# Retention and two gated layers on one core: another form of the gate, a third place for products, other orders at the ends

### What does this kernel compute?

```python
# retention: q, k, v of (4, 8, 768, 64)
state = gamma * state + einsum('bhd,bhe->bhde', k[t], v[t])
y[t] = scale * einsum('bhd,bhde->bhe', q[t], state)
x = y.transpose(0, 2, 1, 3).reshape(3072, 512)
# first layer, w_in 512x2048, w_out 2048x512
h = x @ w_in
g = where(h >= 1, h, where(h <= -1, 0, (h + 1) ** 2 / 4))
x = g @ w_out
# second layer, w1, w2 512x1024, w3 1024x1024, w_out 1024x512
h = ((x @ w1) * (x @ w2)) @ w3
return h @ w_out
```

### What does the change do?

The gate was made as max(min(u, 1)·u, h) for blocks C11 and C12, with u = relu(h/2 + 1/2) from ScalarE, and as max of h and the square of a twice clipped u for C22 and C21, with three activations. Now every block has two activations, u and its square, and one VectorE operation, min(max(h, 1), u²). The buffer of the second layer's products has three places instead of two, and the waits count by three. The order of some calls changes in the last batch of the up-projection, at its last unit, and at the first unit of the second layer.

```diff
-        p_buf = sb("p_buf", Z + 36864, [P, 2, 3, TB])
+        p_buf = sb("p_buf", Z + 36864, [P, 3, 3, TB])
...
                 # load_raw2, b == 1
-                        for s in range(2):
+                        for quad in range(LAST - 2, LAST + 1):
                             for half_ in range(2):
-                                sp.wait_ge(p_stored[s][half_], 16 * (LAST + 1) // 2)
+                                sp.wait_ge(p_stored[quad % 3][half_], 16 * (quad // 3 + 1))
...
-                    sp.wait_ge(p_stored[block // 2][block % 2], 16 * (4 * b + 2 * e + 2))
+                    for quad in range(QUADS * b + 4 * e + block // 2, QUADS * b + 4 * e + 4, 2):
+                        sp.wait_ge(p_stored[quad % 3][block % 2], 16 * (quad // 3 + 1))
...
             # ScalarE: relu(c, n)
-                nc.scalar.activation(dst, src, ACT.Relu, bias=half[:, 0:1], scale=0.5
-                                     ).then_inc(relu_done[c] if c in squared else clipped[c], 1)
-                if c in clipped:
-
-                    act.wait_ge(clipped[c], 2 * n + 1)
-                    nc.scalar.activation(dst, dst, ACT.Relu, bias=half[:, 1:2], scale=-1.0).then_inc(clipped[c], 1)
-                    act.wait_ge(clipped[c], 2 * n + 2)
-                    nc.scalar.activation(dst, dst, ACT.Square, bias=half[:, 1:2], scale=-1.0).then_inc(relu_done[c], 1)
+                nc.scalar.activation(dst, src, ACT.Relu, bias=half[:, 0:1], scale=0.5).then_inc(raised[c], 1)
+                act.wait_ge(raised[c], n + 1)
+                nc.scalar.activation(dst, dst, ACT.Square, bias=half[:, 1:2]).then_inc(relu_done[c], 1)
...
             # snap2(c, n)
-                if n >= 2 and c == C22:
-                    act.wait_ge(p_done[1], n - 1)
-                elif n >= 2:
-                    act.wait_ge(p_stored[n % 2][at], 16 * (n // 2))
+                if n >= 3 and c == C22:
+                    act.wait_ge(p_done[1], n - 2)
+                elif n >= 3:
+                    act.wait_ge(p_stored[n % 3][at], 16 * (n // 3))
...
                 # ScalarE, n == LAST
                     relu(C12, n - 1)
-                    relu(C11, n)
                     snap(C12, n)
                     down_high(dn, 0)
                     snap(C22, n)
                     down_high(dn, 1)
+                    relu(C11, n)
                     unit_high(STAGED_UNIT - 2)
...
                 # ScalarE, b > 0 and q == 1
                     relu(C11, n)
+                    if b == BATCH - 1:
+                        snap(C11, n + 1)
                     relu(C21, n - 1)
-                    snap(C11, n + 1)
+                    if b < BATCH - 1:
+                        snap(C11, n + 1)
                     relu(C22, n)
...
                 # ScalarE, the other units
                 if n > 0:
                     relu(C12, n - 1)
+                if b == BATCH - 1:
+                    snap(C12, n)
                 relu(C11, n)
                 if b < BATCH - 1 and 2 <= q <= CPB:
                     decay_state(CPB * (b + 1) + q - 2)
-                snap(C12, n)
+                if b < BATCH - 1:
+                    snap(C12, n)
                 snap(C22, n)
...
             # VectorE: gate(c, n)
                 dve.wait_ge(relu_done[c], n + 1)
-                if c in squared:
-                    nc.vector.scalar_tensor_tensor(out=u, in0=u, scalar=1.0, in1=u, op0=ALU.min,
-                                                   op1=ALU.mult).then_inc(squared[c], 1)
-                    dve.wait_ge(squared[c], n + 1)
-                nc.vector.tensor_tensor(dst, u, h, ALU.max).then_inc(gate_done[c], 1)
+                nc.vector.scalar_tensor_tensor(out=dst, in0=h, scalar=1.0, in1=square, op0=ALU.max,
+                                               op1=ALU.min).then_inc(gate_done[c], 1)
...
                 # VectorE, n == LAST
                     gate(C12, n - 1)
+                    add(C22, n)
                     down_low(dn, 0)
-                    add(C22, n)
                     add(C12, n)
+                    unit_low(STAGED_UNIT - 3)
                     down_low(dn, 1)
                     unit_low(STAGED_UNIT - 2)
...
                 # VectorE, b > 0 and q == 1
                     gate(C12, n - 1)
+                    if chunk is None:
+                        add(C22, n)
                     gate(C11, n)
...
-                add(C22, n)
+                if not (b == BATCH - 1 and q == 1):
+                    add(C22, n)
...
-                if LAST - 5 <= n:
+                if LAST - 5 <= n < LAST - 1:
                     unit_low(DOWN_UNIT + n - (LAST - 5))
...
                 # VectorE, second layer, after add2(C12, n)
+                if n == 0:
+
+                    unit_low(UP2_UNIT + 2)
+                    add2(C11, 1)
                 multiply(C12, n)
-                if n < LAST:
+                if 0 < n < LAST:
                     add2(C11, n + 1)
...
-                if n < 6:
+                if 0 < n < 6:
                     unit_low(UP2_UNIT + 2 + n)
```

More of the change, by code:

```diff
@@ L158, in retention_two_layers @@
         x1_stored = sems("x1_stored", 4)
-        p_stored = [sems(f"p_stored{s}_", 2) for s in range(2)]
+        p_stored = [sems(f"p_stored{s}_", 2) for s in range(3)]
         out_stored = sems("out_stored", 4)
@@ L196, in retention_two_layers @@
         relu_done = sems("relu_done", 4)
-        squared = {c: sem(f"squared{c}") for c in (C11, C12)}
-        clipped = {c: sem(f"clipped{c}") for c in (C22, C21)}
+        raised = sems("raised", 4)
         gate_done = sems("gate_done", 4)
@@ L435, in store_p @@
                 sp.wait_ge(p_done[half_], n + 1)
-                sp.dma_start(p_dram[b, 2 * (q % 2) + half_, q // 4, :, q // 2 % 2, :], p_buf[:, n % 2, half_, :]
-                             ).then_inc(p_stored[n % 2][half_], 16)
+                sp.dma_start(p_dram[b, 2 * (q % 2) + half_, q // 4, :, q // 2 % 2, :], p_buf[:, n % 3, half_, :]
+                             ).then_inc(p_stored[n % 3][half_], 16)
             def load_raw2(block, b):
@@ L992, in snap2 @@
                     act.wait_ge(dn.lo, 4 * len(DOWN))
-                if n >= 2 and c == C22:
-                    act.wait_ge(p_done[1], n - 1)
-                elif n >= 2:
-                    act.wait_ge(p_stored[n % 2][at], 16 * (n // 2))
+                if n >= 3 and c == C22:
+                    act.wait_ge(p_done[1], n - 2)
+                elif n >= 3:
+                    act.wait_ge(p_stored[n % 3][at], 16 * (n // 3))
                 act.wait_ge(up2_done[p], n + 1)
-                nc.scalar.copy(p_buf[:, n % 2, at, :], ps[:, bank, 0:TB]).then_inc(done, 1)
+                nc.scalar.copy(p_buf[:, n % 3, at, :], ps[:, bank, 0:TB]).then_inc(done, 1)
             act.dma_start(out2_at((out2_raw, w3_raw), 0, LO), w_out2_d[0]).then_inc(weights_loaded[0], 16)
@@ L1316, in gate @@
                 if c == C21:
-                    u, h = dst, ps[:, up_banks(n)[0], 0:TB]
+                    square, h = dst, ps[:, up_banks(n)[0], 0:TB]
                 else:
-                    u, h = u_buf[:, (3 * n + (C11, C22, C12).index(c)) % 2, :], dst
+                    square, h = u_buf[:, (3 * n + (C11, C22, C12).index(c)) % 2, :], dst
                 dve.wait_ge(relu_done[c], n + 1)
-                if c in squared:
-                    nc.vector.scalar_tensor_tensor(out=u, in0=u, scalar=1.0, in1=u, op0=ALU.min,
-                                                   op1=ALU.mult).then_inc(squared[c], 1)
-                    dve.wait_ge(squared[c], n + 1)
-                nc.vector.tensor_tensor(dst, u, h, ALU.max).then_inc(gate_done[c], 1)
+                nc.vector.scalar_tensor_tensor(out=dst, in0=h, scalar=1.0, in1=square, op0=ALU.max,
+                                               op1=ALU.min).then_inc(gate_done[c], 1)
             def down_sum(ph, x_no):
@@ L1421, in add2 @@
                 dve.wait_ge(snapped, n + 1)
-                block_ = p_buf[:, n % 2, at, :]
+                block_ = p_buf[:, n % 3, at, :]
                 nc.vector.tensor_tensor(block_, ps[:, bank, 0:TB], block_, ALU.add).then_inc(up2_added[c], 1)
@@ L1429, in multiply @@
                     dve.wait_ge(up2_added[C11], n + 1)
-                    a, other, done = p_buf[:, n % 2, 0, :], ps[:, up2_banks(n)[0], 0:TB], p_done[0]
+                    a, other, done = p_buf[:, n % 3, 0, :], ps[:, up2_banks(n)[0], 0:TB], p_done[0]
                 else:
@@ L1433, in multiply @@
                     dve.wait_ge(up2_added[C22], n + 1)
-                    a, other, done = p_buf[:, n % 2, 1, :], p_buf[:, n % 2, 2, :], p_done[1]
+                    a, other, done = p_buf[:, n % 3, 1, :], p_buf[:, n % 3, 2, :], p_done[1]
                 nc.vector.tensor_tensor(a, a, other, ALU.mult).then_inc(done, 1)
             nc.vector.memset(half[:, 0:1], 0.5)
-            nc.vector.memset(half[:, 1:2], 1.0)
+            nc.vector.memset(half[:, 1:2], 0.0)
```

### What does the profiler show before the change?

One profiled execution on the slowest core, in us unless ns is written; L12 is line 12 of the kernel. 1 busy time (PEld: TensorE's weight loads), 2 busy tenths in 40 slices (PEclk: granted clock), 3 DMA queues, 4 the chain that ended last, 5 costly groups with the idle time before them and its releaser, 6 DMA issues.

```text
span 967.7 us, 16412 instructions
## 1 busy us (share of the span) xinstructions
PE 953.0 (98%) x6322; PEld 913.2 (94%) x6322; DVE 724.4 (75%) x1011; ACT 519.9 (54%) x836; POOL 131.1 (14%) x140
## 2 busy tenths in 40 slices
PE   9999999999999999999999999999999999999998
PEld 7778889999999998999999999999999999999998
DVE  5688879678868889998769598877455463698874
ACT  4456768668667888644444445534123132455453
POOL 1644100010100443000000021530000003100000
PEclk9999999999999999999999999999999999999999
DMA  9836444653653594363352634431221115445331
GB/s 338 276 129 199 154 170 137 198 160 116 191 164 108 179 288 163 116 195 132 114 197 83 229 99 147 168 111 52 90 90 58 50 59 179 144 164 190 126 126 66
DMA packets 78638, 144.02 MB, mean 149 GB/s; under 512 B 7520, under 2 KB 47200, under 8 KB 78560
## 3 DMA queue, kind: packets, MB, share of 16 engines
q1 hardware_dynamic: 76752, 140.61, 43.2%
q10 hardware_dynamic: 1808, 2.36, 0.7%
HBM read 90.51 MB, written 52.43 MB: 148 GB/s over the span
## 4 chain that ended last, share of the span: by engine, by line
PE 75%; DVE 10%; DMA 7%; ACT 3%; issue 2%; POOL 0%; SPq 0%; ACTq 0%; DVEq 0%
PE ps L681 35%; PE ps L747 33%; DVE weights L1243 2%; PE ps L614 2%; DMA q_cols<-in_chunks 2%; PE ps L642 2%; DMA p_scratch<-p_buf 2%; PE ps L669 2%; DVE g_buf L1325 1%; DVE x_parts L1362 1%; DMA g_scratch<-g_last 1%; DVE u_buf L1322 1%; DMA raw_regions<-in_w_up 1%; DMA w_raw<-in_w 1%; PE ps L632 1%
## 5 line engine op out<-in xcount | busy, mean ns | idle before, releaser
L681 PE MATMUL ps<-x_parts,weights 128*128 128x384 f32 x2688 | 480.7, 336 | 6.1 <-DVE g_buf L1311 2.6
L681 PEld LDWEIGHTS ps<-x_parts,weights 128*128 128x128 f32 x2688 | 463.9, 188 | 16.5 <-issue 6.2
L747 PE MATMUL ps<-x_parts,weights 128*128 128x384 f32 x2016 | 352.5, 335 | 1.4 <-DVE x_parts L1362 1.2
L747 PEld LDWEIGHTS ps<-x_parts,weights 128*128 128x128 f32 x2016 | 349.2, 188 | 4.4 <-DVE x_parts L1362 3.0
L953 ACT CAST x_parts<-raw 128x768 fp32r<-128x768 f32 x168 | 139.5, 837 | 163.2 <-PE ps L747 134.6
L1362 DVE TENSOR_TENSOR x_parts<-raw,x_parts 128x768 fp32r<-128x768 f32 x168 | 160.7, 960 | 58.9 <-ACT x_parts L953 58.5
L998 ACT COPY p_buf<-ps 128x384 f32<-128x384 f32 x96 | 46.1, 480 | 146.6 <-PE ps L681 101.0
L1423 DVE TENSOR_TENSOR p_buf<-ps,p_buf 128x384 f32<-128x384 f32 x96 | 53.2, 554 | 81.3 <-PE ps L681 78.4
L1341 DVE TENSOR_TENSOR raw<-raw 128x768 f32<-128x768 f32 x96 | 91.7, 957 | 0.8
L1178 POOL TENSOR_TENSOR raw_regions<-raw_regions 128x256 f32<-128x256 f32 x25 | 24.0, 960 | 456.4 <-DMA raw_regions<-in_w_up 218.0
L924 ACT ACTIVATE u_buf<-g_buf,half 128x384 f32<-128x384 f32 x96 | 58.3, 614 | 38.5 <-DVE g_buf L1311 24.7
(11 more groups left out here) (76 smaller groups left out, 674.0 us busy)
## 6 DMA issues: line engine op xcount, KB each, us to landing
raw<-g_scratch SPq DMA_DIRECT2D x64, 384.0 KB, 4.8
g_scratch<-g_buf SPq DMA_DIRECT2D x96, 192.0 KB, 1.9
k_rows<-in_chunks SPq DMA_DIRECT2D x24, 512.0 KB, 4.9
p_scratch<-p_buf SPq DMA_DIRECT2D x64, 192.0 KB, 1.9
raw<-p_scratch SPq DMA_DIRECT2D x32, 384.0 KB, 5.3
raw_regions<-in_w_up SPq DMA_DIRECT2D x14, 512.0 KB, 4.9
k_cols<-in_chunks SPq DMA_DIRECT2D x24, 256.0 KB, 4.1
q_cols<-in_chunks SPq DMA_DIRECT2D x24, 256.0 KB, 4.2
```

Of the source, the lines that this page charges most:

```text
L681: last = nc.tensor.matmul(ps[:, bank, 0:TB], weights[:, region, op, w, kc * P:(kc + 1) * P], x_parts[:, slot, x, kc * TB:(kc + 1) * TB], s ...
L747: last = nc.tensor.matmul(ps[:, lo + mp, 0:TB], weights[:, region, op, w, mp * P:(mp + 1) * P], x_parts[:, slot, x, jj * TB:(jj + 1) * TB] ...
```

### What were the times without the change?

| | |
|---|---|
| median of 3 runs | 966.43 us (965.92 to 966.55) |
| the profiled execution | 969.47 us, span 967.7 us |
| TensorE matmul, busy | 953.0 us (98%) |
| TensorE weight load, busy | 913.2 us (94%) |
| VectorE, busy | 724.4 us (75%) |
| ScalarE, busy | 519.9 us (54%) |
| GpSimd, busy | 131.1 us (14%) |
| DMA | 144.02 MB, 149 GB/s on average |
| granted TensorE clock | 1.0 |

### What happened to the run time?

The edit hardly moved the run time (-0.48%).

The changed kernel takes 963.48 us (median of 10 runs, 960.97 to 966.52) against 967.11 us (965.92 to 971.63) for the kernel before in the same series: ratio 0.9952, 95% interval 0.9937 to 0.9968. That is faster by 0.32 to 0.63%. A second series, further down, gave 0.9928 (0.9913 to 0.9942).

What follows compares the result with a forecast made beforehand. TensorE was taken to bound the kernel, busy 953.0 us of 967.7 us. From 966.4 us, 2.3 us at the handover and 0.9 us in the second layer left 963.2 us, given as 963.4 us; range 961.3 to 966.3 us.

Steps and rivals of the forecast that it cites:

- only TensorE's idle time can be won: Whole kernel: TensorE busy 953.0 us of a 967.7 us span, so vector or scalar savings return only its idle time.
- The handover from the first up- to the down-projection: There, moved copy and add mostly remove 3.4 us of TensorE waits, some returning at the operands; 2.3 us taken.
- Off the path: VectorE's 42 us saved counts only in about the last seven units, freeing about 9 us of a 93% full queue.
- The second layer: Third place removes 0.9 us of copies' waits, moved weight split touches 1.3 us; 0.9 of 2.2 us taken.
- The total: Whole kernel: 963.4 us given; faster by over 0.2% at 0.70, within 0.2% at 0.23.
- The feared slowdown: Handover: C11's and C12's second activation grows three waits by 0.6 us each, about 968.2 us; slower by over 0.2%: 0.07.

Runs made afterwards that it cites:

- second series: Whole change run again against the kernel before, on the experiments' chip beside new gate with third place: 963.01 us, ratio 0.9928 (0.9913 to 0.9942).

### Why was the prediction right, and for which parts of it by another way?

The main cause: the new form of the gate, which takes the min-and-square of two blocks in four off VectorE's list, gained 4.4 us with nothing else changed (964.89 against 969.33 us, ratio 0.9958), and the third place for products took 3.1 us off alone (966.23 against 969.33 us, ratio 0.9968). Together, with every order as before, they gave a ratio of 0.9935, the whole change beside it 0.9928. In the gate's edit the loss of VectorE's operation and of the third activation of C22 and C21 came together; that the first carries the gain is argued from the chain of waits, not shown by a run of its own.

1. **That only TensorE's idle time can be won was right.** TensorE was busy 98% of the span. VectorE lost 43.0 us of work, and the kernel gained 3.6 us in the first series. Between 240 and 320 us VectorE's busy time fell from 61.99 to 54.40 us and TensorE's stayed 80.00.

2. **The handover from the first up- to the down-projection was named rightly, at about its size; the part given to the orders was not.** The forecast was that the adds' and the copy's waits (3.4 us) mostly go, that some comes back at the next operand, net 2.3 us. After the change the matmul's waits for add and copy are 0.8 us, and the operand's wait rose from 1.2 to 2.4 us. Net 3.4 + 1.2 = 4.6 before, 0.8 + 2.4 = 3.2 after: 1.4 us in the matmul's rows, 2.2 us in the weight load's (8.4 to 6.2 us, with the idle time there for which the profile names no cause). Only these sums bear the reading: with the first layer untouched the add and the copy came to between 1.8 and 3.4 us in three traces and the operand to between 1.2 and 2.8, while the sum stayed at 4.3 to 4.6 us; in the four traces with the new gate it was 3.0 to 3.3. But the forecast credited the copy moved ahead of a gate and the earlier add. Those changed orders alone, with the old gate, gave a ratio of 1.0010 (0.9997 to 1.0022): VectorE was still busy for 81.53 of the 90 us, and the waits summed to 4.6 us as before. With the gate alone and the old orders VectorE was at 73.06 us and the first layer 3.2 us shorter. Here the full queue had to lose work before anything was gained. Whether the orders add something once it has is open: beside the new gate and the third place they are worth 1.2 us by the medians, 964.26 to 963.01 us, and the runs' times overlap.

3. **"Off the path" was wrong for the first batch.** The 42 us on VectorE were said to count only in the last seven units. Before, the weight load waited 2.4 us in the first batch for q loads that SyncE issues behind stores of gated blocks; after the change it waited 0.2 us, and 0.8 us in a second trace of the changed kernel. All four traces with the old gate have 2.1 to 2.5 us of this wait, the four with the new gate 0.8 us or less. The forecast doesn't mention it. What had held the load back stands in the chain of waits: the min-and-square of 0.65 us, the gate's last operation of 0.57 us, a store, then the load.

4. **The second layer was mis-sized, 0.9 us forecast and 3.7 us measured** (237.8 to 234.1 us for its up-projection). Of two terms, the waits for weights (1.3 us) and for the copy (0.9 us), 2.2 us, about half was expected back. First, nearly all of both had one root, the place of a product whose store hadn't landed: the third place alone left 0.2 us of the 2.2 and took 3.4 us off the stage. Second, the rows were too small. A matmul of 384 columns lasts 334 ns in the profile, where the end of a matmul is modelled and not observed, and the next one starts 174 ns later (234.1 us over 1,344 products), so the first 160 ns of every wait, and all of shorter ones, are hidden in these rows under the product before. The rows of the weight load show the waits nearly in full. From 600 to 850 us, before:

```profile
PEld ps L681 <- issue: 2.8, 5, 1.1
PEld ps L681 <- ACT p_buf L998: 1.6, 2, 1.1
PEld ps L681 <- DVE x_parts L1412: 0.7, 2, 0.4
```

And after the change:

```profile
PEld ps L681 <- DVE x_parts L1410: 0.7, 2, 0.4
PEld ps L681 <- issue: 0.3, 1, 0.3
PEld ps L681 <- DVE p_buf L1421: 0.2, 1, 0.2
```

That is 5.1 us before and 1.2 us after, 3.9 us less against a stage that is 3.7 us shorter. The other kernels agree: with the third place alone 3.6 us less for a stage 3.4 us shorter, with the order of unit 0 alone 2.0 less for 1.9. The Trainium skill, TensorE: Matmul & The Clock Gate, section Single matmul latency, gives (398 + N)/2.4 ns for the latency of a single warm bf16 matmul, 326 ns for N = 384 as an estimate from that page. The profile's modelled 334 ns, for fp32r operands, lies within 3% of it; no run here observes the latency itself.

5. **The total was met partly by chance.** 3.2 us were forecast, 3.6 came in the first series (963.48 against 967.11 us) and 6.9 in a second one (963.01 against 969.90 us). By stages the first profiled execution gained 3.7 us in the first layer and 3.7 in the second, 7.4, and lost 2.8 in the fold, where nothing was changed. In the fold a load landed after 12.02 us instead of 10.71, TensorE waited 2.1 us for GpSimd, and then ran at a lower clock. The granted clock, in the fifth column, behind the busy time of PE:

```profile
26.50:28.70 2.20, 0.17 (x1) 1.00 0.86 314
...
30.30:32.20 1.90, 1.90 (x21) 0.50 0.58 198
```

Idle from 26.7 to 28.8 us, it came down from the 2.4 GHz level to 1.2 GHz, and the 16 products at L642 took 1.71 us in the chain where they had taken 0.88. From the end of the wait to the next L614 the same products took 6.63 us, not 5.05. In that series three of ten executions had a mean granted clock of 0.998, and they took 964.85, 965.26 and 966.52 us; the seven with 1.000 have a median of 962.01. In the second series the profiled execution gained 2.5 us in the first layer and 3.7 in the second, its fold took 71.5 us, and all six runs lay between 962.60 and 964.07. So a chance delay in the first stage held part of the gain back in the profiled execution. Whether such delays lowered the median of the first series is not shown: the clocks of the kernel before there aren't on record, and of the 35 executions of it beside the experiments five had a mean granted clock of 0.998 too. What the rest of the distance between 3.6 and 6.9 us comes from isn't settled; the kernel before differed by 2.8 us between the series too, and the intervals of the two ratios, 0.9937 to 0.9968 and 0.9913 to 0.9942, overlap.

6. **The feared slowdown didn't come.** It was that C11's and C12's second activation of 614 ns delays ScalarE's copies at the handover and each of three waits there grows by 0.6 us. The gate alone, with the orders that would have suffered, was faster by 4.4 us. TensorE's wait for the copy fell from 0.8 to 0.3 us and the add's from 2.6 to 0.3; the operand's rose from 1.2 to 2.4 us, within the 1.2 to 2.8 us that it has with the old gate. ScalarE's busy time from 320 to 410 us was 73.08 us against 72.69: the third activation of C22 and C21, now gone, pays for the new one.

### What carries over to other kernels?

Where TensorE is 98% busy, look at the few places where it waits and follow each wait back through the lists of the other engines: the row that names VectorE and weights was a store not yet landed, and the row that names a load was a gate. There, less work on a full engine or one more buffer place helped, by 4.4 and 3.1 us, while another order in a full queue left 4.6 us of waits and gained nothing. Before a shift between two wait rows is put down to a change, look at a trace in which that stage is untouched. To size such a gain take the weight load's idle time, not the matmul's, whose rows here hid 1.7 us of 3.9.

### What did the hardware show that had not been expected?

A single idle spell of some 2 us can cost some 1.5 us more at the lower clock, and need not. After 1.80 us of waiting at 377 us, in the kernel with the first layer's orders alone, the granted clock was 0.57 from 380 to 384 us; after 2.13 us at 26.7 us in the changed kernel it was 0.50 from 30.3 to 32.2 us. A spell of 1.99 us at 328.9 us, in that same kernel with the orders alone, was followed by a granted clock of 1.00 throughout. The Trainium skill, TensorE: Matmul & The Clock Gate, Part 1: The HAM clock gate, names the same two states, 1.2 GHz idle and 2.4 GHz busy; the 0.50 agrees.
